# Two small operations of VectorE change places in a fused Fourier layer and rational FFN

**Profile.** One profiled execution on the slowest core, in us unless ns is written; L12 is line 12 of the kernel. 1 busy time (PEld: TensorE's weight loads), 2 busy tenths in 40 slices (PEclk: granted clock), 3 DMA queues, 4 the chain that ended last, 5 costly groups with the idle time before them and its releaser, 6 DMA issues.

```text
span 1445.9 us, 21576 instructions
## 1 busy us (share of the span) xinstructions
PE 1393.1 (96%) x7498; PEld 972.8 (67%) x7498; DVE 1324.2 (92%) x1650; ACT 1252.1 (87%) x1657; POOL 630.4 (44%) x417
## 2 busy tenths in 40 slices
PE   7998999999999999999999999999989999999987
PEld 2876766667667676776766676776766666666666
DVE  5676989989999889899999999999999999999998
ACT  3577989988989989889879988988988999999986
POOL 0000444444444444444445445544545555555554
PEclk8999999999999999999999999999999999999999
DMA  8885665666556655555555545555545555555443
GB/s 257 265 258 137 151 152 136 143 144 137 108 124 150 142 119 134 136 114 118 110 120 114 126 108 123 124 113 111 114 105 108 107 94 110 118 108 110 86 97 70
DMA packets 97913, 188.07 MB, mean 130 GB/s; under 512 B 11216, under 2 KB 57744, under 8 KB 97808
## 3 DMA queue, kind: packets, MB, share of 16 engines
q0 software_dynamic: 29952, 98.58, 36.8%
q1 hardware_dynamic: 67856, 88.12, 20.7%
HBM read 50.60 MB, written 37.49 MB: 61 GB/s over the span
## 4 chain that ended last, share of the span: by engine, by line
PE 52%; DVE 20%; ACT 16%; issue 8%; DMA 2%; POOL 2%; SPq 0%; ACTq 0%; DVEq 0%; POOLq 0%
PE h_ps L552 18%; PE o_ps L582 7%; PE o_ps L567 6%; PE o_ps L569 6%; DVE num L1073 4%; DVE den L1067 4%; DVE g_hi L1062 4%; DVE num L1087 4%; PE d L529 3%; ACT sq L779 3%; ACT den L776 3%; ACT num L782 3%; ACT sq L846 3%; PE d L493 2%; POOL g_lo L1148 2%
## 5 line engine op out<-in xcount | busy, mean ns | idle before, releaser
L1148 POOL TENSOR_TENSOR g_lo<-num,sq 128x940 fp32r<-128x940 f32 (+1 forms) x205 | 453.1, 2210 | 153.2 <-DVE num L1073 153.1
L1140 POOL DMA_DIRECT2D den<-sq x208 | 182.5, 877 | 649.6 <-ACT sq L779 345.4
L567 PE MATMUL o_ps<-g_hi,wout_hi 128*128 128x470 f32 (+1 forms) x832 | 342.0, 412 | 1.0 <-DVE g_hi L1062 1.0
L569 PE MATMUL o_ps<-g_hi,wout_lo 128*128 128x470 f32 (+1 forms) x832 | 310.3, 374 | 0.0
L552 PE MATMUL h_ps<-yt_hi,win_hi 128*128 128x470 f16 (+1 forms) x832 | 302.2, 363 | 3.7 <-DVE num L1090 3.7
L552 PE MATMUL h_ps<-yt_hi,win_lo 128*128 128x470 f16 (+1 forms) x832 | 300.1, 361 | 0.0
L552 PE MATMUL h_ps<-yt_lo,win_hi 128*128 128x470 f16 (+1 forms) x832 | 300.0, 361 | 0.0
L1090 DVE SCALAR_TENSOR_TENSOR num<-num,coef,h_ps 128x940 f32<-128x940 f32 (+1 forms) x208 | 245.2, 1179 | 7.4
L1073 DVE SCALAR_TENSOR_TENSOR num<-num,a_sb,den 128x940 f32<-128x940 f32 (+1 forms) x208 | 244.6, 1176 | 0.1
L1062 DVE SCALAR_TENSOR_TENSOR g_hi<-num,a_sb,sq 128x940 fp32r<-128x940 f32 (+1 forms) x208 | 244.5, 1175 | 0.0
L779 ACT ACTIVATE sq<-h_ps,coef 128x940 f32<-128x940 f32 (+1 forms) x208 | 214.6, 1032 | 32.1 <-POOL g_lo L1148 31.9
(11 more groups left out here) (161 smaller groups left out, 1576.8 us busy)
## 6 DMA issues: line engine op xcount, KB each, us to landing
den<-sq POOLq DMA_DIRECT2D x200, 470.0 KB, 4.4
spec<-s1w SPq DMA_DIRECT2D x64, 192.0 KB, 2.7
z_in<-spec SPq DMA_DIRECT2D x96, 128.0 KB, 2.5
spec<-s_out SPq DMA_DIRECT2D x96, 128.0 KB, 1.9
xw<-in_x SPq DMA_DIRECT2D x31, 384.0 KB, 4.7
out_t<-o_sb SPq DMA_DIRECT2D x25, 470.0 KB, 4.0
zp_in<-spec SPq DMA_DIRECT2D x22, 480.0 KB, 5.3
inv_in<-in_inv SPq DMA_DIRECT2D x96, 64.0 KB, 2.2
```

The lines of the kernel that those rows point to most:

```text
L567: pe.matmul(o_ps[:, h, 0:w], wout_hi[:, f, h * P:(h + 1) * P], g_hi[q % 3][:, j, 0:w], start=f == 0, stop=False)
L569: mm = pe.matmul(o_ps[:, h, 0:w], wout_lo[:, f, h * P:(h + 1) * P], g_hi[q % 3][:, j, 0:w], start=False, stop=False)
L1148: pool.tensor_tensor(g_lo[r % 2][:, :, 0:cols(r)], ring(num, r), ring(sq, r), ALU.mult).then_inc(n_g, 1)
```

**Old kernel.**

| | before |
|---|---|
| time, median of 3 runs | 1448.93 us (1446.75 to 1450.62) |
| time of the profiled execution | 1448.17 us |
| its span | 1445.9 us |
| TensorE (PE) busy | 1393.1 us, 96% |
| VectorE (DVE) busy | 1324.2 us, 92% |
| ScalarE (ACT) busy | 1252.1 us, 87% |
| GpSimd (POOL) busy | 630.4 us, 44% |
| chain that ended last | PE 52%, DVE 20%, ACT 16%, issue 8% |

**Task.**

```python
# spectral layer: x is (4, 3008, 256)
X = rfft(x, axis=1);  Xr, Xi = X.real, X.imag
Yr = Xr @ w_r - Xi @ w_i + b_r
Yi = Xr @ w_i + Xi @ w_r + b_i
Y = sign(Y) * max(abs(Y) - 0.01, 0)        # for Yr and Yi
y = irfft(Yr + 1j * Yi, n=3008, axis=1)    # 12032 tokens of 256

# FFN with a rational function, d_ff = 2048
h = y @ w_in
P = a0 + a1*h + a2*h**2 + a3*h**3
Q = 1 + abs(b0)*abs(h) + abs(b1)*h**2
out = (P / (Q + 1e-6)) @ w_out
```

**Change tried.** In VectorE's loop over the slots, `lower_x` moves from ahead of `multiplied` to behind it, and `soft` (with `measure_x`, in the two slots that have it) from ahead of `remainder` to behind it. No operation is added or left out, and no wait is changed.

```diff
-                if q == 0:
-                    lower_x(PRE, d0[:, :])
-                if q - 1 in S2_AT and q >= 2:
-                    lower_x(S2_AT[q - 1], d0[:, :])
                 if q - 1 in Y_AT:
                     n = Y_AT.index(q - 1)
                     measure(n, d0)
...
                 if 0 <= q - 2 < NS and late(q - 2):
                     multiplied(q - 2)
+                if q == 0:
+                    lower_x(PRE, d0[:, :])
+                if q - 1 in S2_AT and q >= 2:
+                    lower_x(S2_AT[q - 1], d0[:, :])
                 if 0 <= q - 1 < NS:
                     rounded(q - 1)
                 if 1 <= q <= KH:
                     split_lo(KH + q - 1, o_ps[:, q - 1, :])
                 if q - 1 in S5_AT and S5_AT[q - 1] // KH not in LATE_TILES:
                     split_lo(S5_AT[q - 1], d0[:, :])
+                if 0 <= q - 2 < NS and late(q - 2):
+                    remainder(q - 2)
+                    if on_vector(q - 2):
+                        lower(q - 2)
                 if q - 2 in S2_AT:
                     soft(S2_AT[q - 2], d1)
                 for n in (2, 3):
                     if q == X_AT[n] + 1:
                         measure_x(n, d1[:, D:D + S1N])
-                if 0 <= q - 2 < NS and late(q - 2):
-                    remainder(q - 2)
-                    if on_vector(q - 2):
-                        lower(q - 2)
```

**Outcome.** About level: a run takes 0.14% less time than it did.

| | before | after |
|---|---|---|
| time, median of 20 runs | 1448.63 us (1446.71 to 1450.62) | 1446.01 us (1444.60 to 1449.17) |
| span of the profiled execution | 1445.9 us | 1444.1 us |
| VectorE busy | 1324.2 us | 1333.8 us |

The ratio is 0.9986, with a 95% interval of 0.9980 to 0.9993: the change makes the kernel 2.6 us faster, an effect of 0.14%.

A forecast was written before the change was run, and what follows sets the result against it. The prediction took TensorE as the bound up to about 1,060 us, with only its waits to give back: 2 to 4 us for g_lo plus 1 to 2 us for s_out, about 4 of 1448.9, hence 1445 us (range 1438 to 1451).

The forecast's parts named there:

- What bounds it: From 250 to 1,060 us TensorE is busy 798.01 of 810 us; VectorE reordering can return at most its 11.7 us of waits.
- VectorE's 42 us of waiting for ScalarE: VectorE idles 27.6 us for neg and 14.8 us for xt; remainder and denominator product fill these, a mostly hidden gain.
- The waits for g_lo, 2 to 4 us: Of TensorE's 5.3 us of waits for GpSimd's g_lo, four places give 0.5 to 1.1 us each, 2 to 4 us.
- The waits for s_out, 1 to 2 us: Of TensorE's 5.8 us in thirteen waits for ScalarE's copy, 1 to 2 us come back, as g_lo holds ScalarE only little.
- What moves back has slack: Lower part begins at 709.09 us, TensorE takes its product at 713.16 us; one more operation ahead still leaves about 2 us.
- The strongest way to the other side: Threshold ends up to 1.19 us later, TensorE waits before writing d1; 0.3 us in some 25 slots makes about 1456 us.
- the 0.5 to 1.1 us that I had given to a place: Gain claimed at each of four places where TensorE waits for g_lo, as the remainder ends up to 1.1 us sooner.
- Behind it nothing changes: Behind the stretch with spectral work, which ends at about 1,060 us, the change was to have no effect.
- the size of 4 us: Whole predicted gain: waits for g_lo and s_out together give about 4 us of 1448.9, hence 1445 us.

**Why the prediction was right in size and wrong in several of its terms.**

**The main cause.** The kernel is 2.6 us faster (ratio 0.9986, 0.9980 to 0.9993) because the remainder now stands ahead of the soft threshold on VectorE, so that GpSimd's g_lo is ready sooner and TensorE's product with it starts sooner. With that half alone the kernel took 1447.36 us against 1449.05 us (ratio 0.9988, 0.9979 to 0.9997), and TensorE's waits were those of the full change within 0.1 us, those for g_lo at 1.6 us instead of 5.3 us. With the other half alone, the lower part of the spectrum behind the product with the denominator, the ratio was 1.0005 (0.9994 to 1.0015). With the remainder moved only from slot 78 of the FFN's 208 slots on it was 0.9978 (0.9968 to 0.9987), so the gain is made in the second half of the stretch with spectral work.

**What bounds it: right in the engine, wrong in the measure.** The prediction said that TensorE is full (798 of 810 us from 250 to 1,060 us), so that only its 11.7 us of waits (5.8 for s_out, 5.3 for g_lo and 0.6 ahead of a transform step) can be given back, and that VectorE's 42 us of waiting for ScalarE are mostly hidden. Those 42 us became 10 us, and 20.4 us of new waiting for num: an engine that is not the bottleneck runs ahead and stops at its next input. With the lower part moved alone none of TensorE's waits changed by more than 0.1 us. But TensorE's waits in the profile were not what the gain came out of: their sum in that stretch is 11.7 us before and 11.9 us after, while the kernel after is 1.7 us ahead by the end of it.

**The waits for g_lo, 2 to 4 us: right in the sum, but only a small part of that sum is the gain.** They fell by 3.7 us, at four places. Two of them, of 1.24 and 1.26 us, and one of 0.58 us are gone, but by 671 us the kernel was level with before (-0.07 us), as new waits had come in and behind these slots. Only the fourth stayed won: 0.66 us at the longest wait, of 2.26 us before and 1.58 us after. Another 1.5 us came from four slots, at 772, 886, 1,001 and 1,066 us, in which the product with g_lo had started 0.18 to 0.41 us late and the profile shows at most 0.25 us of idle time, because a matmul's record of 0.37 us covers the first 0.16 us of such a delay. The prediction has no term for them. With the remainder moved from slot 78 on alone, the waits for g_lo in the stretch fell only from 5.3 to 4.7 us, and that kernel had all of the gain.

I had also taken each place to gain by its own swap. At the longest wait, at 737 us, where VectorE makes the coefficients of a new batch, the full change left 1.58 us, the swap in that slot and two others alone 1.92 us, and the swap in all slots but those three 1.96 us. So half of it comes from the slots before, in which VectorE gets a head start, and half from the slot's own swap. The swap in the three worst slots alone gained nothing clear (0.9997, 0.9988 to 1.0005).

**The waits for s_out, 1 to 2 us: wrong.** TensorE's waits for this copy, which ScalarE makes, rose from 5.8 to 6.7 us. The copy stands at the end of ScalarE's own row of work, and TensorE, which comes sooner to the place, waits longer for it: the wait at 1,010 us grew from 1.26 to 1.58 us, and took back the 0.31 us that the slot before it had won.

**What moves back has slack: right for the lower part, wrong for the threshold in one slot.** The strongest way to the other side, TensorE waiting for the threshold before it writes the PSUM bank that the threshold reads, did happen, in one slot instead of some 25. At 405 us the wait ahead of TensorE's transform step grew from 0.65 to 2.10 us, and in both kernels TensorE began 0.10 us behind the threshold's end. The step that the prediction left out is that in this slot VectorE also works on the coefficients, so that no slack was left. The swap there is not all of the loss, though. The slot is 0.60 us longer in the full change; with the old order put back in it alone the wait was 0.99 us, a wait of 0.59 us for g_lo came back, and the slot was 0.25 us shorter (times: 0.9977, 0.9968 to 0.9986, which overlaps with the full change). With the swap in it, but not in the slot at 366 us, it was as long as before: the wait was 1.5 us, and the one of 0.58 us for g_lo was gone. So the 0.6 us won at 366 us and the 0.6 us lost here belong together.

**A term that was missing: the measurement of x.** Two slots, at 366 and 655 us, have a chain of nine small operations on VectorE between threshold and remainder, and the change moves the remainder ahead of it all. That removed two waits of 1.24 and 1.26 us for g_lo, more than the 0.5 to 1.1 us that I had given to a place. But g_lo then ran under the last of the small operations, held it up for 1.5 us, and TensorE waited 0.76 and 0.77 us for the next num.

**"Behind it nothing changes": wrong.** From 1,060 us on the full change won another microsecond: 0.53 us in the slot at 1,066 us, named above, and 0.83 us between 1,077 and 1,098 us, of which a little was lost later. In the latter stretch TensorE has its longest wait, 3.54 us before (it ends at 1,084.76 us) and 3.62 us after, and about its end falls to half clock (1.2 GHz, a granted clock of 0.50). Windows of the kernel before, and then of the kernel after (the granted clock is the third number from the end):

```profile
1080.00:1084.00 4.00, 1.22 (x6) 0.74 (x4) 3.96 (x5) 1.04 (x1) 1.46 (x1) 0.92 0.48 89
1084.00:1086.00 2.00, 1.24 (x3) 1.12 (x4) 2.00 (x3) 1.26 (x2) 0.70 (x1) 0.50 0.00 0
1086.00:1088.00 2.00, 2.00 (x6) 0.66 (x6) 2.00 (x3) 1.97 (x3) 0.88 (x1) 0.50 0.17 34
1088.00:1090.00 2.00, 2.00 (x6) 0.75 (x5) 1.96 (x2) 0.79 (x1) 1.92 (x1) 0.50 1.06 197
1090.00:1092.00 2.00, 2.00 (x11) 1.59 (x10) 2.00 (x3) 1.09 (x2) 0.25 (x1) 0.96 0.12 21
```

```profile
1080.00:1084.00 4.00, 0.38 (x2) 0.24 (x2) 3.96 (x5) 1.30 (x2) 2.17 (x1) 1.00 0.20 38
1084.00:1086.00 2.00, 2.00 (x8) 1.00 (x8) 2.00 (x3) 2.00 (x3) 0.67 (x1) 0.72 0.00 0
1086.00:1088.00 2.00, 2.00 (x6) 0.75 (x5) 2.00 (x2) 1.77 (x2) 1.13 (x2) 0.50 0.66 128
1088.00:1090.00 2.00, 2.00 (x10) 1.50 (x9) 1.97 (x3) 0.99 (x2) 1.26 (x1) 0.93 0.65 117
1090.00:1092.00 2.00, 2.00 (x12) 1.34 (x11) 2.00 (x3) 2.00 (x4) 0.46 (x1) 1.00 0.03 8
```

Taking twice the missing share of each window as time at 0.50, before has 6.8 us of it and after 3.4 us. All five traced kernels with the remainder moved at the end of the spectral stretch had the shorter stretch, all three without it the longer one. Why is open: the wait in front of it was no shorter.

So the size of 4 us came out near the 2.6 us partly by luck: of its terms one was wrong in sign, most of another gave nothing that lasted, and about 2.3 us of what was won, in the four slots and behind 1,077 us, stood in no term.

**What to carry to other kernels.**

Moving work into an idle gap of an engine that is not the bottleneck pays only through what it hands to the bottleneck sooner; the rest comes back as a new wait one operation later. Read the gain off the bottleneck itself, but not off the sum of its waits: here that sum went from 11.7 to 11.9 us while time was won. Set the starts of the same instruction in both kernels side by side, slot by slot, since a short delay can hide under the record of the matmul ahead of it. When the order in one engine changes, look for the slots that have extra work in them (here coefficients and scales of a new batch), since the largest gains of single slots and the one loss of slack lay there, and ask for each moved operation what it will now run beside.

**What the runs showed of the hardware.**

**An operation of VectorE held up by one of GpSimd.** picks (128x128, fp32 to bf16, one tensor input in SBUF) took 0.276 to 0.279 us in all four of its places in every kernel where it did not meet g_lo. In the two slots where the change let them meet it took 1.34 to 1.78 us and ended 0.09 to 0.10 us behind g_lo's end, in all four traced kernels with that order. The Trainium skill, "SBUF — State Buffer", section "Who interferes with whom", states that a tensor_scalar of VectorE can enter a mode with two ports, and that it then contends with GpSimd for a shared pair, where whichever starts first keeps it for the whole instruction. The trace agrees: g_lo started first (at 363.88 us, picks at 364.71 us), and picks ended just behind it.

**Half clock behind short waits.** Behind TensorE's longest wait for g_lo, at about 737 us, the granted clock fell to half in three of the four traced kernels that waited 1.92 us or more (2.25, 1.92 and 1.96 us, but not 2.26 us in the kernel before), and in none of the four that waited 1.58 to 1.63 us. A kernel that had it lost 1.4 us between 738 and 777 us against one that had not. One of the five kernels that waited 1.57 to 1.58 us at 1,010 us had it there. So a wait that is cut from 2.26 to 1.58 us may be worth more than 0.68 us on average over runs. With one trace a kernel this is not shown.
